# Rounding all high parts of the expert and output weights on GpSimd instead of loading three of four pieces twice

**Trace summary.** How to read it: one execution, slowest core, us unless ns; L and a number is a source line. 1 busy time by engine, 2 the same in 40 slices (tenths; PEclk the granted TensorE clock), 3 DMA queues, 4 the chain that set the end, 5 groups by cost and what they waited for, 6 DMA issues and landing times.

```text
span 901.1 us, 15584 instructions
## 1 busy us (share of the span) xinstructions
PE 883.5 (98%) x5262; PEld 792.4 (88%) x5263; DVE 494.5 (55%) x984; ACT 275.7 (31%) x566; POOL 318.2 (35%) x281
## 2 busy tenths in 40 slices
PE   8999999999999999999999999999999999999996
PEld 7999999888888888888888988998898898898886
DVE  5687888754665653745447427715804833752430
ACT  3233323222322322343343133224225314421320
POOL 6678888637775453866300000010010010000001
PEclk9999999999999999999999999999999999999999
DMA  7694545254986483885310100010010010000000
GB/s 281 201 327 157 188 149 186 78 189 104 300 291 209 134 294 81 295 284 167 104 36 1 53 17 0 25 45 0 0 70 0 0 61 9 0 18 18 0 9 27
DMA packets 41263, 99.29 MB, mean 110 GB/s; under 512 B 5833, under 2 KB 23505, under 8 KB 41233
## 3 DMA queue, kind: packets, MB, share of 16 engines
q0 software_dynamic: 19184, 52.92, 17.4%
q1 hardware_dynamic: 19872, 42.84, 14.7%
q10 hardware_dynamic: 2176, 3.15, 1.0%
HBM read 82.55 MB, written 16.34 MB: 110 GB/s over the span
## 4 chain that ended last, share of the span: by engine, by line
PE 42%; issue 41%; DMA 6%; POOL 5%; DVE 3%; ACT 1%; POOLq 0%; SPq 0%; DVEq 0%; ACTq 0%
PE bank L1333 9%; PE bank L1180 5%; PE bank L1182 5%; PE bank L1181 5%; PE bank L1289 4%; PE bank L1286 3%; DMA out<-Ob,tok_u 3%; POOL meta L597 2%; PE bank L1264 2%; PE bank L1340 2%; DMA W_high<-in_moe_w 2%; PE bank L1277 2%; POOL out L621 2%; PE bank L1206 1%; PE bank L1223 1%
## 5 line engine op out<-in xcount | busy, mean ns | idle before, releaser
L621 POOL DMA_INDIRECT out<-Ob,tok_u x24 | 23.6, 984 | 434.8 <-ACT Ob L775 434.8
L1150 DVE TENSOR_TENSOR tt<-bank,hf 128x512 f32<-128x512 f32 x72 | 49.8, 691 | 197.1 <-ACT hf L759 196.4
L1180 PE MATMUL bank<-XFH,GU_high 128*128 128x512 f32 x396 | 154.0, 389 | 0.0
L1181 PE MATMUL bank<-XFL,GU_high 128*128 128x512 f32 x396 | 154.0, 389 | 0.0
L1182 PE MATMUL bank<-XFH,GU_low 128*128 128x512 f32 x396 | 154.0, 389 | 0.0
L1182 PE MATMUL bank<-WOH,HTL 128*128 128x384 f32 x288 | 96.3, 334 | 0.0
L1180 PE MATMUL bank<-WOH,HTH 128*128 128x384 f32 x288 | 96.3, 334 | 0.0
L1181 PE MATMUL bank<-WOL,HTH 128*128 128x384 f32 x288 | 96.2, 334 | 0.0
L514 POOL TENSOR_TENSOR W_low<-W_raw,W_high 128x1536 fp32r<-128x1536 f32 (+2 forms) x24 | 84.3, 3517 | 24.4 <-DMA W_high<-in_moe_w 23.3
L761 ACT CAST HTH<-hf 128x512 fp32r<-128x512 f32 x72 | 44.7, 621 | 155.5 <-DVE hf L1156 155.5
L1181 PEld LDWEIGHTS bank<-XFL,GU_high 128*128 128x128 f32 x396 | 74.3, 188 | 15.4
(11 more groups left out here) (230 smaller groups left out, 1744.1 us busy)
## 6 DMA issues: line engine op xcount, KB each, us to landing
tok<-in_rkv SPq DMA_DIRECT2D x26, 576.0 KB, 4.0
W_raw<-in_moe_w POOLq DMA_DIRECT2D x12, 768.0 KB, 13.1
W_high<-in_moe_w POOLq DMA_DIRECT2D x12, 768.0 KB, 15.0
Rt<-in_r_t SPq DMA_DIRECT2D x26, 256.0 KB, 4.4
W_raw<-in_moe_w POOLq DMA_DIRECT2D x6, 1024.0 KB, 7.7
W_high<-in_moe_w POOLq DMA_DIRECT2D x6, 1024.0 KB, 10.2
xr<-x_sorted SPq DMA_DIRECT2D x28, 192.0 KB, 5.2
y_sorted<-y_out SPq DMA_DIRECT2D x27, 192.0 KB, 4.2
```

The costliest lines, as they stand in the source:

```text
L621: pool.indirect_dma_start(out=out, out_offset=bass.IndirectOffsetOnAxis(ap=tok_u[:, row_tile:row_tile + 1], axis=0), in_=Ob[:, t % 2, :], ...
L1150: dve.tensor_tensor(tt[:, :], bank[f % 2][:, :], hf[:, f % 2, :], ALU.mult)\
L1180: pe.matmul(dst, lh, rh, start=first, stop=False)
L1181: pe.matmul(dst, lh, rl, start=False, stop=False)
```

**Timings so far.**

| | before |
|---|---|
| time, median of 3 runs | 900.68 us |
| the profiled execution: its own time, its span | 902.69 us, 901.1 us |
| TensorE matmul busy | 883.5 us, 98% |
| VectorE busy | 494.5 us, 55% |
| ScalarE busy | 275.7 us, 31% |
| GpSimd busy | 318.2 us, 35% |
| read from HBM | 82.55 MB |
| queue of GpSimd's DMAs | 52.92 MB, 17.4% of 16 engines' span |

**Computes.**

```python
def _moe_ref(x, expert_emb, tau, w1, w2):      # x: 3072 x 384, F = 1024
    ...
    expert_idx = np.argmax(logits, axis=1)
    ...
    for e in range(E):
        mask = expert_idx == e
        h = np.maximum(x[mask] @ w1[e], 0.0)
        out[mask] = gate_w[mask, None] * (h @ w2[e])

def _moe2_ref(x, w_gate, w_val, w_out, rms_g): # d_ff = 1536
    rms = np.sqrt(np.mean(x * x, axis=-1, keepdims=True) + 1e-06)
    xn = x / rms * rms_g
    g = xn @ w_gate
    silu = g * (1.0 / (1.0 + np.exp(-g)))
    return (silu * (xn @ w_val) @ w_out).astype(np.float32)
```

**Modification.** Before, pieces 1, 2 and 3 were loaded twice: once raw, and once into the high part's buffer with the rounding done by the DMA; GpSimd rounded piece 0 alone. Now every piece is loaded once, and GpSimd rounds each one with a cast ahead of its subtraction.

```diff
-            rounded = (1, 2, 3)
-
             def split_pieces(k, before, pieces, loaded, whole):
-                for m, (src, raw, high, _) in enumerate(pieces):
+                for m, (src, raw, _, _) in enumerate(pieces):
                     pool.dma_start(raw, src).then_inc(loaded[m], 16)
-                    if m in rounded:
-                        pool.dma_start(high, src).then_inc(loaded[m], 16)
                 n = len(pieces) * (k + before)
                 for m, (_, raw, high, low) in enumerate(pieces):
-                    if m in rounded:
-                        wait_alone(pool, loaded[m], 32 * (k + 1))
-                    else:
-                        wait_alone(pool, loaded[m], 16 * (k + 1))
-                        pool.tensor_copy(high, raw).then_inc(s_wh, 1)
-                        wait_alone(pool, s_wh, (len(pieces) - len(rounded)) * (k + before)
-                                   + [i for i in range(len(pieces)) if i not in rounded].index(m) + 1)
+                    wait_alone(pool, loaded[m], 16 * (k + 1))
+                    pool.tensor_copy(high, raw).then_inc(s_wh, 1)
+                    wait_alone(pool, s_wh, n + m + 1)
                     pool.tensor_tensor(low, raw, high, ALU.subtract).then_inc(s_wl, 1)
                 wait_alone(pool, s_wl, n + len(pieces))
                 pool.sem_inc(whole, 1)
```

**Outcome.** The edit cost 0.91% of the run time.

| | before | after |
|---|---|---|
| time, median of 4 runs | 900.53 us (900.25 to 901.66) | 908.67 us (905.33 to 912.78) |
| ratio after to before | | 1.0091, 95% interval 1.007 to 1.0112 |
| profiled execution: its own time, its span | 902.69 us, 901.1 us | 905.33 us, 903.7 us |
| GpSimd busy | 318.2 us | 336.3 us |
| read from HBM | 82.55 MB | 65.05 MB |

The account below looks back on a forecast made before the run. The prediction took the expert stage from 250 us on as bound by TensorE. Its terms, +2.5 us at expert 2's release and -1.9 us at a tile's rows, summed to +0.6 us: 901.3 us, range 899.5 to 903.6.

Parts of the forecast that it names:

- Bound by TensorE, and expert 2's split the one release that TensorE waits for: Expert stage from 250 us on: TensorE bounds; among splits of experts 2 to 7 only expert 2's showed, a 0.4 us wait.
- GpSimd's time for expert 2: Expert 2's split: first piece no earlier than 230.49 us, casts 6.3, subtractions 14.4, gaps about 1, together 21.7 us.
- The price of that wait: TensorE at expert 2's release: split ends near 252.0 instead of 249.15 us, so TensorE loses about 2.5 us.
- From there GpSimd never waits again: Expert 2's split after its first raw piece: casts and subtractions follow with gaps of 0.1 to 0.2 us, 21.7 us.
- The rival that was named: Three-tile experts: slow casts or a late first piece use up 2 us slack, TensorE waits 1 us three times; 906 us; slower 0.25.
- The later experts stay hidden: Splits of later experts: 29 us between starts of expert 6 and the next, for some 5 us landing and 21.7 us work.
- About 1.9 us given back at a tile's rows: TensorE's waits for a tile's rows, 2.0 us in two: rows no longer queue behind weights, so most should go.

**Why the prediction was wrong.**

The forecast was 901.3 us (899.5 to 903.6), no measurable change: about 2.5 us lost at the later release of one expert's weights, 1.9 us given back at the loads of a tile's rows. Measured were 908.67 us against 900.53 us, 0.91% slower. The main cause: with three more casts per expert, GpSimd's split of the weights became longer and lost most of its gaps, and this idled TensorE at two places; behind the longer of these waits its granted clock fell to half. At about 246 us TensorE waited 3.2 us instead of 0.4 us for the weights of expert 2. And near 405 us five short VectorE operations were held behind GpSimd's instructions, until TensorE waited for VectorE. With both undone (expert 2 alone loaded and split as before the change, the five operations run two tiles earlier, all other casts kept) the kernel took 901.12 us, ratio 1.0005 (0.9996 to 1.0015).

What each of the two is worth depends on which is undone first. Of the 8.1 us of loss, 5.75 us stayed with expert 2 alone put back (906.42 against 900.67 us), 5.1 us with the five operations alone moved (905.4 against 900.33 us), and 0.8 us with both (901.12 against 900.33 us). So the release of expert 2 is worth 2.4 or 4.3 us, and the held operations 3.1 or 5.0 us; casts for expert 2 alone, in the kernel before, cost 3.1 us (903.81 against 900.67 us). The runs do not settle which of the two is larger.

- **Bound by TensorE, and expert 2's split the one release that TensorE waits for: right.** After the change that wait was the only one for a release.
- **GpSimd's time for expert 2: about right, the wait partly by luck.** Forecast were 6.3 us of casts, 21.7 us of GpSimd's work from the first piece on and a loss of about 2.5 us. By the forecast's own figures (first piece at 230.49 us, 21.7 us of work, an end at 252.2 instead of 249.15 us) the loss is 3.0 us, so its sum should have read +1.1 and not +0.6 us, 901.8 us, still inside its range. The casts took 1.04 + 1.89 + 1.93 + 1.47 = 6.3 us and the work 21.1 us, but the first piece, which the forecast expected no earlier, came 0.8 us sooner behind its issue than before, so that the split from issue to end was 1.6 us longer and not 3.0 us. The wait still rose by 2.8 us, 0.7 us of it because TensorE was not held for a tile's rows at 214 us.
- **The price of that wait: a term was left out.** The sum put 2.5 us of waiting down as 2.5 us of time. Behind the wait of 3.2 us the granted clock went to 0.50 and took another 1.7 us; in the kernel with the five operations moved, behind 3.3 us of wait, 2.9 us. In the kernel before, with the release of expert 2 made late by nothing but five fills of a spare buffer, a wait of 4.0 us came with the same fall and a loss of 6.0 us.
- **"From there GpSimd never waits again" was counted as GpSimd's time alone, and its price for VectorE put at nothing: this is the step that failed.** The gaps were where VectorE's short operations ran. An operation on 128x4 elements, 0.17 us by itself, took 3.46 us and ended with GpSimd's subtraction. In the kernel with expert 2 alone put back, three of the five were held for 7.4 us together, TensorE waited 3.6 us for the next rows that VectorE hands it, and the clock stood at 0.50 from 410 to 416 us. In the profiled execution after the change two were held, for 4.8 us, and TensorE waited 1.2 us with no fall of the clock; this was the quickest of the four runs, so that the full hold is seen only in the traces of the other kernels. How many of the five meet a GpSimd instruction differs between the traces, from one to three. That this makes the spread of 7.5 us fits what followed: with the five moved to where GpSimd is idle the runs lay 0.9 us apart. The rival that was named, casts that slow beside VectorE's work, looked at the smaller side: a cast of 1,536 elements took 1.93 instead of 1.47 us, VectorE's operations up to 3.3 us more.
- **What the page could have told.** The kernel before already had the cast of 24 columns at 1.61 us where 0.17 us is its length, and subtractions on VectorE (GU_low) from 0.68 to 4.44 us. The forecast used no row of VectorE beside GpSimd's split.
- **The later experts stay hidden: right.** No wait for their release appeared, and with expert 2 and the five operations dealt with, the other casts cost nothing that can be measured.
- **About 1.9 us given back at a tile's rows: seen in the trace, not in the time.** The waits of TensorE for them went from 2.0 us to none that is listed, but with both losses undone the time is not below that of before. One of the two waits, 0.7 us at 214 us, stood ahead of the first load that the change touches, so it was not the change's to remove. Both were read from an execution of 902.69 us, above the median of 900.53 us, and no trace shows how much of them a usual execution has. So where the gain went stays open; moving the five operations may also have cost something, which no run tried by itself.

The Trainium skill, in the page "SBUF — State Buffer", section "Who interferes with whom", says that VectorE and GpSimd share a pair of ports, that a copy, cast or tensor_scalar of VectorE in a two-port mode, or any operation with two inputs in SBUF while GpSimd reads SBUF, contends with GpSimd, and that the one that comes second blocks for the whole instruction of the first. By that rule the five operations, all from SBUF, could each wait for one GpSimd instruction. The traces agree: held operations ended within 0.04 us of GpSimd's instruction, and VectorE's operations with one input in PSUM kept their length (hr 420 ns before, 419 ns after; hTL 425 ns in both). In which mode the copies ran no trace tells.

**What to carry to other kernels.**

Before GpSimd's idle time is filled, look at what VectorE does beside it: here a chain of short dependent operations ran in the gaps, and each of its links could grow to the length of a GpSimd instruction. And a wait of some 3 us on a TensorE that is otherwise always busy is to be priced at its length plus what the clock takes behind it, 1.7 to 2.9 us here; where runs of a changed kernel spread out, compare the mean granted clock of the runs first, since the profiled execution may be the one that was spared.

**What the runs showed of the hardware that was not expected.**

- VectorE's length of an operation on 4 columns lay between 0.16 and 3.46 us, by what GpSimd was doing; even a tensor_scalar with one tensor input (128x4) took 3.37 us beside a subtraction.
- TensorE's clock stayed at 1.00 behind waits of 0.4 and 1.2 us, and fell to 0.50 behind waits of 3.2, 3.3, 3.6, 3.7 and 4.0 us. What the fall cost did not follow the length of the wait: 1.7 us behind 3.2 and 4.0 us, 2.9 us behind 3.3 and 3.6 us. With 28 transposes in place of the idle time the clock stayed at 1.00.
- 17.5 MB less to read from HBM (82.55 to 65.05 MB) bought no time that was measured; with both losses undone, 67.67 MB were read and the time was still that of before.
